# RWKV and two MLPs in one kernel: a first product over 256 aligned columns in four of six groups

**Trace summary.** One profiled execution on the slowest core, in us unless ns is written; L12 is line 12 of the kernel. 1 busy time (PEld: TensorE's weight loads), 2 busy tenths in 40 slices (PEclk: granted clock), 3 DMA queues, 4 the chain that ended last, 5 costly groups with the idle time before them and its releaser, 6 DMA issues.

```text
span 343.4 us, 8553 instructions
## 1 busy us (share of the span) xinstructions
PE 332.1 (97%) x3184; PEld 311.3 (91%) x3184; DVE 244.0 (71%) x529; ACT 141.6 (41%) x343; POOL 68.7 (20%) x152
## 2 busy tenths in 40 slices
PE   6888999999999999999999999999999999999996
PEld 6767868999998999999899999899999999998996
DVE  4988788999897777597767598687785612766222
ACT  2215765636474222374312275412374412754110
POOL 5654001242301132000324010332030100100100
PEclk9989999999999999999999999999999999999999
DMA  9956825923143320344521354140000100000101
GB/s 153 221 128 190 279 72 155 258 42 57 23 71 68 52 69 3 45 51 65 113 52 19 44 85 56 38 90 2 2 4 0 42 6 2 0 3 1 48 0 46
DMA packets 89251, 22.79 MB, mean 66 GB/s; under 512 B 83423, under 2 KB 87674, under 8 KB 89210
## 3 DMA queue, kind: packets, MB, share of 16 engines
q1 hardware_dynamic: 87984, 21.84, 31.4%
q10 hardware_dynamic: 1226, 0.41, 0.7%
HBM read 19.87 MB, written 2.36 MB: 65 GB/s over the span
## 4 chain that ended last, share of the span: by engine, by line
PE 90%; DVE 4%; ACT 1%; DMA 1%; issue 1%; POOL 1%; DVEq 0%; ACTq 0%; POOLq 0%
PE hid L621 14%; PE hid L625 12%; PE hid L622 12%; PE acc L633 7%; PE acc L634 7%; PE acc L641 4%; PE acc L640 3%; PE acc L1484 3%; PE pair_a L1405 3%; PE pair_a L633 2%; PE y_ps L1442 2%; PE pair_a L634 2%; PE pair_b L634 2%; PE pair_b L641 2%; PE pair_b L633 2%; PE pair_a L640 2%
## 5 line engine op out<-in xcount | busy, mean ns | idle before, releaser
L1071 ACT ACTIVATE g_hi<-hid 128x256 fp32r<-128x256 f32 x58 | 22.2, 384 | 93.9 <-PE acc L641 80.8
L621 PE MATMUL hid<-xc_hi,w_hi 128*128 128x256 f32 x216 | 54.8, 286 | 1.3 <-DVE xc_lo L1304 0.8
L1324 DVE SCALAR_TENSOR_TENSOR g_lo<-hid,g_hi 128x256 fp32r<-128x256 f32 x58 | 24.4, 420 | 43.0 <-ACT g_hi L1071 43.0
L622 PE MATMUL hid<-xc_hi,w_lo 128*128 128x256 f32 x216 | 52.9, 277 | 0.0
L1092 DVE SCALAR_TENSOR_TENSOR cg<-h_all,cols,cg 128x256 f32<-128x256 f32 x96 | 46.1, 481 | 8.5 <-ACT cg L1034 7.7
L621 PEld LDWEIGHTS hid<-xc_hi,w_hi 128*128 128x128 f32 x216 | 40.6, 188 | 3.9 <-ACT xc_hi L1063 1.5
L622 PEld LDWEIGHTS hid<-xc_hi,w_lo 128*128 128x128 f32 x216 | 40.6, 188 | 0.0
L633 PE MATMUL acc<-w_hi,g_hi 128*128 128x384 f32 x116 | 40.0, 345 | 0.0
L634 PE MATMUL acc<-w_lo,g_hi 128*128 128x384 f32 x116 | 39.1, 337 | 0.0
L621 PE MATMUL hid<-x_hi,win_hi 128*128 128x258 f32 (+1 forms) x144 | 38.5, 296 | 0.4 <-ACT x_hi L983 0.3
L622 PE MATMUL hid<-x_hi,win_lo 128*128 128x258 f32 (+1 forms) x144 | 36.7, 283 | 0.0
(11 more groups left out here) (196 smaller groups left out, 762.1 us busy)
## 6 DMA issues: line engine op xcount, KB each, us to landing
v_in<-in_v SPq DMA_DIRECT2D x12, 192.0 KB, 3.2
lent<-in_moe_w_ch SPq DMA_DIRECT2D x6, 384.0 KB, 5.3
lent<-in_moe_w_in SPq DMA_DIRECT2D x6, 256.0 KB, 4.6
lent<-in_moe_w_out SPq DMA_DIRECT2D x4, 384.0 KB, 6.9
w_two<-in_w SPq DMA_DIRECT2D x6, 192.0 KB, 5.7
k_two<-in_k SPq DMA_DIRECT2D x6, 192.0 KB, 5.2
bv<-in_k SPq DMA_DIRECT2D x6, 192.0 KB, 3.2
ruk<-in_r SPq DMA_DIRECT2D x6, 192.0 KB, 3.0
```

Of the source, the lines that this page charges most:

```text
L621: pe.matmul(out_ps, wh, xh, start=i == 0, stop=False)
L622: pe.matmul(out_ps, wl, xh, start=False, stop=False)
L1071: act.activation(relu_parts(n, j)[0], hid[j % 2][:, 0:GP], ACT.Relu)\
L1324: dve.scalar_tensor_tensor(out=low, in0=hid[j % 2][:, 0:GP], scalar=0.0, in1=high.bitcast(F32), op0=ALU.max, op1=ALU.subtract).then_inc(s_ ...
```

**Old kernel.**

| | us |
|---|---|
| median of 3 runs (343.74 to 345.39) | 344.19 |
| span of the profiled execution (its device time was not noted apart from the span) | 343.4 |
| TensorE busy, matmuls | 332.1 (97%) |
| TensorE weight loads, beside them | 311.3 (91%) |
| VectorE | 244.0 (71%) |
| ScalarE | 141.6 (41%) |
| GpSimd | 68.7 (20%) |

**Task.**

```python
for t in range(S):
    cur = np.einsum('bhd,bhe->bhde', u[None] * kt, vt)
    y[:, :, t] = np.einsum('bhd,bhde->bhe', rt, state + cur)
    state = wt[:, :, :, None] * state + np.einsum('bhd,bhe->bhde', kt, vt)
x = y.transpose(0, 2, 1, 3).reshape(B, S, H * D)

h = np.maximum(x @ w_in, 0.0)              # the first product ("hidden")
conv_out[:, s] = sum(conv_w[k] * h[:, s + k - 1] for k in range(3))   # zero beyond a sequence
x = (h * sigmoid(conv_out)) @ w_out        # the second product ("project")

xn = (x - mean(x)) / sqrt(var(x) + 1e-06) * g_ln
out = x + np.maximum(xn @ w_ch1, 0.0) @ w_ch2   # "hidden2", "project2"
```

**Patch.** x's tiles are now flat buffers. In groups that begin a sequence (0 and 3) a row has 258 columns, in the others 256, so that its three rows are 1024 bytes apart and the product reads all of them from the row's start. Groups 1 and 2 now do what 4 and 5 did: 256 columns, two columns of h kept by GpSimd. The column that a tile shares with the group before is written only there, and the copies of the left halo fall away for these groups. Buffers lie in another order, with gaps. The row load of r for tile 8 is issued behind the second hidden step of group 2, and pieces of attention from tile 8 on hang behind other steps.

```diff
+        FIRST_LAG = 1
-        x_hi = [sb(f"x_hi{s}", [P, KD, WIN], F32R) for s in range(WSLOTS)]
-        x_lo = [sb(f"x_lo{s}", [P, KD, WIN], F32R) for s in range(WSLOTS)]
-
-        h_all = sb("h_all", [P, HBUFS * WIN])
-        cg = sb("cg", [P, (HBUFS + 2) * GP])
...
+        less = sb("less", [P, 1])
+        x_hi0 = sb("x_hi0", [P, KD * WIN], F32R)
+        h_kept = sb("h_kept", [P, JF, 2])
+        sb("gap0", [P, 8])
+        x_hi1 = sb("x_hi1", [P, KD * WIN], F32R)
+        h_all = sb("h_all", [P, HBUFS * WIN])
+        sb("gap1", [P, 64])
+        g_hi = [sb(f"g_hi{i}", [P, GP], F32R) for i in range(2)]
+        g_lo = [sb(f"g_lo{i}", [P, GP], F32R) for i in range(2)]
+        cg = sb("cg", [P, (HBUFS + 2) * GP])
+        x2 = sb("x2", [P, G, DM])
+        raw_piece = sb("raw", [P, PIECE])
+        sb("gap2", [P, 16])
+        x_lo0 = sb("x_lo0", [P, KD * WIN], F32R)
+        sb("gap3", [P, 24])
         xc_hi, xc_lo = sb("xc_hi", [P, KD, GP], F32R), sb("xc_lo", [P, KD, GP], F32R)
-        h_kept = sb("h_kept", [P, JF, 2])
+        x_lo1 = sb("x_lo1", [P, KD * WIN], F32R)
+
+        def begins(g):
+            return g < FIRST_LAG or g * G % SEQ == 0
+
+        def ends(g):
+            return g < FIRST_LAG - 1 or (g + 1) * G % SEQ == 0
+
+        def x_of(pair, g):
+
+            row = WIN if begins(g) else GP
+            return pair[g % WSLOTS][:, 0:KD * row].rearrange("p (a n) -> p a n", a=KD)
+
+        def right_edge(g):
+            return slice(WIN - 1, WIN) if begins(g) else slice(GP - 1, GP)
+
+        def tile_columns(n):
+
+            g, b = n // G, n % G
+            skip = 0 if begins(g) or b else 1
+            first = 1 + b * P if begins(g) else b * P - 1 + skip
+            return slice(first, first + P - skip), slice(skip, P)
...
-            ("hidden", 2, 1): [("row_k", 8)],
-            ("conv", 2, 2): [("ru", 8)],
+            ("hidden", 2, 1): [("row_k", 8), ("row_r", 8)],
...
-            ("gate", 2, 7): [("ruk", 8)],
-            ("project", 2, 5): [("y", 7), ("x", 7), ("row_r", 8)],
+            ("gate", 2, 7): [("ru", 8)],
+            ("project", 2, 5): [("y", 7), ("x", 7), ("middle", 8)],
+            ("project", 2, 6): [("ruk", 8)],
...
-            ("project2", 2, 2): [("mask", 8), ("middle", 8)],
-            ("add", 1, 0): [("ruk", 9), ("row_k", 9)],
-            ("hidden2", 2, 5): [("sc", 8)],
-            ("project2", 2, 4): [("r", 9), ("ke", 8)],
...
+            ("hidden2", 2, 5): [("sc", 8), ("ke", 8)],
...
-        def begins(g):
-            return g < 4 or g * G % SEQ == 0
-
-        def ends(g):
-            return g < 3 or (g + 1) * G % SEQ == 0
...
                 if SLOT[i] in AFTER_GATING:
                     sp.wait_ge(s_g, JF)
+                    sp.wait_ge(s_kept, kept(0, JF - 1))
                     sp.wait_ge(t_c, G)
...
                     if not begins(n):
                         pool.wait_ge(s_g, q - HBUFS + 1)
+                        if q == JF:
+                            wait_for(pool, emptied(1) + emptied(2))
                         pool.wait_ge(s_kept, kept(n - 1, j))
                         pool.tensor_copy(h[:, 0:2], h_kept[:, j, :]).then_inc(s_back, 1)
...
-                    act.activation(x_hi[s][:, :, 1 + b * P:1 + (b + 1) * P],
-                                   y_ps[:, 0:DM].rearrange("p (a s) -> p a s", s=P), ACT.Copy)\
+                    to, of = tile_columns(n)
+                    act.activation(x_of(x_hi, c)[:, :, to],
+                                   y_ps[:, 0:DM].rearrange("p (a s) -> p a s", s=P)[:, :, of], ACT.Copy)\
                        .then_inc(s_xhi, 1)
...
-                    new = slice(0 if begins(n) else 2, WIN)
-                    last = hidden_passes(pe, hid[j % 2][:, 0:WIN - new.start],
+                    size = WIN if begins(n) else GP
+                    last = hidden_passes(pe, hid[j % 2][:, 0:size],
                                          [(win_hi[:, a, j * P:(j + 1) * P],
                                            win_lo[:, a, j * P:(j + 1) * P],
-                                           x_hi[s][:, a, new], x_lo[s][:, a, new]) for a in range(KD)],
+                                           x_of(x_hi, n)[:, a, :], x_of(x_lo, n)[:, a, :]) for a in range(KD)],
```

More of the change, by code:

```diff
@@ L115, in rwkv_mlp_kernel @@
         state = [sb(f"state{i}", [P, PAIRS, 2 * D]) for i in range(2)]
-        x_hi = [sb(f"x_hi{s}", [P, KD, WIN], F32R) for s in range(WSLOTS)]
-        x_lo = [sb(f"x_lo{s}", [P, KD, WIN], F32R) for s in range(WSLOTS)]
-        h_all = sb("h_all", [P, HBUFS * WIN])
-        cg = sb("cg", [P, (HBUFS + 2) * GP])
-        h_sb = [h_all[:, i * WIN:(i + 1) * WIN] for i in range(HBUFS)]
-        c_sb = [cg[:, i * GP:(i + 1) * GP] for i in range(HBUFS)]
-        g_sb = [cg[:, (HBUFS + i) * GP:(HBUFS + i + 1) * GP] for i in range(2)]
-        rows = g_sb[0][0:TAPS * JF + KD, 0:P]
[L127 to L132, removed]
         stats = sb("stats", [P, G, 6])
@@ L137, in rwkv_mlp_kernel @@
         rstd = sb("rstd", [P, G])
-        xc_hi, xc_lo = sb("xc_hi", [P, KD, GP], F32R), sb("xc_lo", [P, KD, GP], F32R)
-        h_kept = sb("h_kept", [P, JF, 2])
+        less = sb("less", [P, 1])
[13 more added lines that the diff above has]
+        sb("gap3", [P, 24])
+        xc_hi, xc_lo = sb("xc_hi", [P, KD, GP], F32R), sb("xc_lo", [P, KD, GP], F32R)
+        x_lo1 = sb("x_lo1", [P, KD * WIN], F32R)
[13 more added lines that the diff above has]
+            return slice(first, first + P - skip), slice(skip, P)
+        x_hi, x_lo = (x_hi0, x_hi1), (x_lo0, x_lo1)
+        h_sb = [h_all[:, i * WIN:(i + 1) * WIN] for i in range(HBUFS)]
+        c_sb = [cg[:, i * GP:(i + 1) * GP] for i in range(HBUFS)]
+        g_sb = [cg[:, (HBUFS + i) * GP:(HBUFS + i + 1) * GP] for i in range(2)]
+        rows = g_sb[0][0:TAPS * JF + KD, 0:P]
+        xc = cg[:, 0:G * DM].rearrange("p (b n) -> p b n", b=G)
         a_hi, a_lo = g_hi, g_lo
-        less = sb("less", [P, 1])
         stage = [x2[:, :, :].rearrange("p a n -> p (a n)"), cg[:, 0:PIECE], h_all[:, 0:PIECE],
-                 sb("raw", [P, PIECE])[:, :], *(t[:, :] for t in lent)]
+                 raw_piece[:, :], *(t[:, :] for t in lent)]
         RAW, AFTER_GATING = 3, (1, 2)
@@ L439, in rwkv_mlp_kernel @@
             ("turn", 2): [("kv", 7)],
-            ("result", 1): [("ru", 9)],
-            ("hidden2", 2, 1): [("scan2", 8)],
-            ("project2", 2, 0): [("r", 8), ("state", 7)],
+            ("hidden2", 2, 1): [("scan2", 8), ("ru", 9)],
+            ("project2", 2, 0): [("r", 8)],
             ("hidden2", 2, 3): [("mid", 8)],
             ("project2", 2, 1): [("sums", 8)],
-            ("hidden2", 2, 4): [("load_v", 8)],
-            ("project2", 2, 2): [("mask", 8), ("middle", 8)],
-            ("add", 1, 0): [("ruk", 9), ("row_k", 9)],
[7 rows of a table removed]
@@ L455, in rwkv_mlp_kernel @@
[L455 to L460, removed]
+            ("hidden2", 2, 4): [("state", 7), ("k", 9)],
+            ("project2", 2, 2): [("bv", 8)],
+            ("hidden2", 2, 5): [("sc", 8), ("ke", 8)],
+            ("project2", 2, 3): [("mask", 8)],
@@ new lines, in rwkv_mlp_kernel @@
+            ("add", 1, 1): [("load_v", 8)],
+            ("project2", 2, 4): [("sums", 9)],
+            ("hidden2", 2, 7): [("r", 9), ("ruk", 9)],
+            ("hidden2", 2, 8): [("w", 9)],
+            ("project2", 2, 6): [("scan1", 9), ("load_v", 9)],
+            ("hidden2", 2, 9): [("scan2", 9)],
+            ("hidden2", 2, 10): [("mid", 9), ("y", 8), ("x", 8)],
+            ("project2", 2, 8): [("row_r", 9)],
+            ("hidden2", 2, 11): [("sc", 9)],
+            ("project2", 2, 9): [("mask", 9)],
@@ L461, in rwkv_mlp_kernel @@
+            ("conv", 3, 0): [("state", 8)],
+            ("hidden", 3, 1): [("kv", 8), ("bv", 9)],
+            ("conv", 3, 1): [("row_k", 9)],
+            ("hidden", 3, 3): [("row_k", 10)],
+            ("project", 3, 0): [("w", 10), ("middle", 9)],
+            ("hidden", 3, 4): [("load_w", 10)],
+            ("gate", 3, 3): [("middle", 10)],
+            ("project", 3, 1): [("ru", 10)],
+            ("gate", 3, 5): [("load_r", 10)],
+            ("gate", 3, 6): [("load_k", 10)],
             ("conv", 3, 7): [("row_r", 10), ("r", 10), ("y", 9)],
-            ("project", 3, 4): [("x", 9), ("load_k", 10)],
+            ("project", 3, 4): [("x", 9)],
@@ L463, in rwkv_mlp_kernel @@
             ("gate", 3, 7): [("scan1", 10)],
[L464 to L468, removed]
[5 rows of a table removed]
+            ("project", 3, 6): [("ke", 9)],
+            ("project", 3, 7): [("late", 2, 10)],
+            ("norm", 3): [("late", 2, 11)],
+            ("turn", 3): [("load_v", 10), ("kv", 9)],
@@ new lines, in rwkv_mlp_kernel @@
+            ("hidden2", 3, 0): [("ruk", 10)],
+            ("hidden2", 3, 1): [("state", 9)],
+            ("hidden2", 3, 3): [("sums", 10)],
+            ("project2", 3, 1): [("k", 10), ("scan2", 10)],
+            ("project2", 3, 2): [("mid", 10)],
```

(52 more changed lines are left out.)

**Estimate beforehand.** TensorE, busy for 97% of the span, was taken to bound the kernel where the change acts. From 344.2 us a block gain of 2.1 was subtracted, other terms counting nothing, giving 342.1 us, between 340.3 and 344.3.

**Outcome.** The edit cost 0.94% of the run time.

The changed kernel takes 347.26 us (median of 7 runs, 346.84 to 350.06) against 344.42 us for the kernel before (7 runs, 343.74 to 345.56): ratio 1.0094, 95% interval 1.0068 to 1.012. It is slower by 0.9%, 2.8 us.

What follows compares the result with a forecast made beforehand.

Steps and rivals of the forecast that it cites:

- GpSimd's added copies: Groups 1 and 2: GpSimd puts two kept columns before every h ahead of ScalarE's convolution; no cost was entered in the sum.
- The rival: Groups 1 and 2: GpSimd's in-order waits delay h's copy, ScalarE, then TensorE; four 1 us waits, 346.2 us; slower 0.08.
- The loads of r and the other pieces of attention are moved to meet that.: GpSimd's list: these moves were to meet the added copies in groups 1 and 2; no separate size given.
- Each of 32 blocks: First products of groups 1, 2, 4, 5: x reading like xc gains 0.06 to 0.07 us each, 1.9 to 2.2 us.
- The lesser rival: First products over x: rows' distance was not the reason, time stays at 344; chance of within 0.5% was 0.32.
- All on the path: Groups 1, 2, 4 and 5: the whole block gain of 1.9 to 2.2 us was to shorten the kernel's time.
- One joined place: Scores and turned keys of tile 8: may save TensorE a change of shape, 0.1 to 0.2 us, counted as nothing.

**Why the prediction was wrong.**

The forecast was 342.1 us, a gain of 2.1; measured were 347.26 against 344.42 us, a loss of 2.8. The main cause is GpSimd's list in group 1: the new operation that keeps h's last columns waits for ScalarE, and behind it stood work of attention that others needed. Group 1 grew from 22.80 to 26.26 us. With that work moved ahead of the copies and nothing else changed, the kernel took 344.43 us and group 1 22.42 us.

- **The step that failed: GpSimd's added copies got no term in the sum, because groups 4 and 5 bear them.** The prediction named the difference itself, "but with little other work on GpSimd", and gave it no price. Group 1 has much of attention on GpSimd, and the change did not touch the order of group 1. The bonus product of tile 5 ran at 90.25 us, 4.6 us behind the operation it had followed at once, and VectorE waited 3.0 us for it. The clearing of k's padding ran at 96.27 us, the load of k came that much later, and VectorE waited 2.0 us. Moved ahead alone, the product brought 345.10 us and the clearing 345.63; each gave back 1.9 us of group 1. The time of the copies themselves costs nothing that is seen: with both moves group 1 holds all of them and is 0.38 us shorter than before.
- **The rival: a bonus product or a copy that waits holds up the copy of h, then ScalarE, then TensorE; 346.2 us.** Right engine, near the right time, but the wrong way round for the changed kernel: the copies of h held up the bonus product. Slower was given a chance of 0.08. The direction that the rival named is real and large: with the kept columns put into the kernel before, in its own order, the kernel took 366.92 us, because GpSimd waited 24.3 us for r of tile 8 with the copies behind it. The change's earlier load removes that one. The loss in group 1 is in that kernel too (26.57 us).
- **"The loads of r and the other pieces of attention are moved to meet that."** Taken on trust. They are moved from group 2 on; group 1 has no such move. A look at what stands behind the two keepings of h in the list of group 1 would have shown it.
- **Each of 32 blocks (nine matmuls of a first product) gains 0.06 to 0.07 us, 1.9 to 2.2 us in all.** The mechanism is right, the size is not. Two columns fewer brought 0.01 us at most with the old layout, and the layout is what gains. But 1.02 us is reached only in groups 1 and 5, against 1.08 to 1.09 before; groups 2 and 4 read the other buffers and stay at 1.06. Exchanging the buffers exchanged the groups. By the blocks that is 16 x 0.065 + 16 x 0.03 = 1.5 us; kernels that differ by the layout took 344.75 and 343.24 us at a like clock (executions with a mean granted clock of 0.998 or more), 1.5 us apart.
- **The lesser rival: the rows' distance is not the reason, and the time stays at 344.** Partly so. With the rows 1032 bytes apart again but read from their start, the blocks still took 1.06 to 1.07 us and the kernel 343.40 us at a like clock, against 344.75 with the layout of before and 343.24 with rows of 1024 bytes. So part of the gain does not need the distance; by the blocks it is less than half, by the times most of it, and that stays open.
- **"All on the path."** Not all. Group 2 spent 22.17 us against 22.02 before, with shorter blocks: GpSimd's product for tile 8 now ran beside VectorE's last two taps of the convolution, which took 1.73 us instead of 1.00, and the last gates came late. With the product behind the group, the taps took 1.00 us, and group 2 21.67 us with the faster buffers. The Trainium skill, SBUF — State Buffer, section "Who interferes with whom", says that VectorE's second pair of ports is shared with GpSimd, as an exclusive lock; the trace agrees: in the kernel whose group 1 was put in order, the first tap began 0.03 us behind a product of 1.00 us and took 1.25 us instead of 0.48, the second, behind the product, 0.49. Group 4 gained 0.02 us of the 0.25 that its blocks suggest; where the rest went was not tested.
- **One joined place may save 0.1 to 0.2 us, counted as nothing.** No stretch shows it; it stays undecided.

**What to carry to other kernels.**

Before an operation that waits is put into an engine's list, read what stands behind it in that list and who needs it: a copy of 0.19 us that had to wait cost VectorE 3.0 us and the kernel 1.9 us, and that the same operation is free in a group with little other work says nothing about a full one. After such a change the whole list has to be ordered anew, first of all in the stage where the operation is new, and an idle wait that was harmless becomes costly as soon as something urgent stands behind it. A gain in a matmul's rate counted here only where the gates at the end of the stage came earlier as well. And before two medians less than 1% apart are compared, the granted clocks of their executions are looked at: two kernels that were 1.0 us apart at a like clock had medians 2.0 us apart.

**What the runs showed of the hardware.**

- How fast TensorE takes the moving operand depends on the buffer and on how it is read, for the same shape: nine matmuls of 256 columns took 1.02 us from buffers that begin 320 bytes beyond a multiple of 512 and 1.06 from buffers 192 bytes beyond, both with rows of 1024 bytes; 1.06 to 1.07 from the same buffers with rows of 1032 bytes; and 1.08 to 1.09 from other buffers when they began two columns into rows of 1032 bytes. Why, and what other places give, is open; weight loads of 188 ns ran beside all of them.
- A product of 1.00 us on GpSimd lengthened an operation of VectorE that began 0.03 us behind it from 0.48 to 1.25 us; the next one, behind the product, took 0.49.
- A stall of TensorE of 15.9 us cost more than itself: the group took 40.68 us, 18.7 us more than before. The granted clock fell during the stall, was 0.50 from 160 to 176 us, and a block of nine matmuls took 1.92 us there instead of 1.08.
- The same kernel comes at several times by what the clock does before the MLPs: with a mean of 1.00, 0.83 and 0.66 from 20 to 30 us, the MLPs began at 29.88, 31.17 and 32.75 us in three profiles. From 20 to 22 us TensorE had been busy for 0.75, 0.81 and 0.83 us; what decides is not shown.
